# One level of Strassen's algorithm in the second FFN, in two phases over supers of 768 tokens

**Trace summary.** The page is one execution under the profiler, slowest core; times in us unless marked ns, Lnnn a source line. Parts: engine busy times, 40 slices in busy tenths (PEclk is TensorE's granted clock), DMA queues, the critical chain, the costliest instruction groups (busy, mean ns, idle before and its releaser), DMA issues.

```text
span 1740.7 us, 20666 instructions
## 1 busy us (share of the span) xinstructions
PE 1706.3 (98%) x7776; PEld 1399.5 (80%) x7776; DVE 754.9 (43%) x1746; ACT 748.4 (43%) x1945; POOL 70.4 (4%) x64
## 2 busy tenths in 40 slices
PE   4899999999999999999999999999999999999999
PEld 3678888888888888888888888888888888888887
DVE  7676565566555555644433222222222222222222
ACT  5566555555555555555555322222222222222222
POOL 1120000000000000000022100000000000000000
PEclk9999999999999999999999999999999999999999
DMA  4342112121211211010033101010101010101000
GB/s 161 109 132 68 39 37 72 35 72 37 72 35 37 72 46 60 24 37 31 1 121 97 49 7 42 7 43 7 42 7 43 7 42 7 43 7 43 7 19 25
DMA packets 42853, 80.00 MB, mean 46 GB/s; under 512 B 4864, under 2 KB 4864, under 8 KB 42752
## 3 DMA queue, kind: packets, MB, share of 16 engines
q1 hardware_dynamic: 42752, 78.66, 13.9%
HBM read 59.77 MB, written 18.87 MB: 45 GB/s over the span
## 4 chain that ended last, share of the span: by engine, by line
PE 95%; DVE 2%; ACT 2%; issue 0%; DMA 0%; SPq 0%; ACTq 0%; DVEq 0%
PE h_ps L347 45%; PE y_ps L388 45%; PE b_ps L305 2%; PE a_ps L323 1%; PE a_ps L324 1%; PE h_ps L313 1%; ACT y_sb L529 1%; PE h_ps L316 1%; PE h_ps L314 1%; PE h_ps L315 1%; DMA k_raw<-k 0%; ACT pT_rest L544 0%; DVE v_lo L608 0%; DVE wi_lo L188 0%; DVE g_lo L661 0%
## 5 line engine op out<-in xcount | busy, mean ns | idle before, releaser
L347 PE MATMUL h_ps<-x_hi,wi_hi 128*128 128x512 f32 x1152 | 462.5, 402 | 0.0
L347 PE MATMUL h_ps<-x_hi,wi_lo 128*128 128x512 f32 x1152 | 450.8, 391 | 0.0
L347 PE MATMUL h_ps<-x_lo,wi_hi 128*128 128x512 f32 x1152 | 449.0, 390 | 0.0
L655 DVE SCALAR_TENSOR_TENSOR g_full<-h_ps,g_full 128x512 f32<-128x512 f32 x144 | 99.6, 692 | 471.1 <-ACT g_full L495 471.1
L495 ACT ACTIVATE g_full<-h_ps 128x512 f32<-128x512 f32 x144 | 86.1, 598 | 458.8 <-PE h_ps L347 458.8
L661 DVE TENSOR_TENSOR g_lo<-g_full,g_hi 128x512 fp32r<-128x512 f32 x288 | 199.3, 692 | 180.9 <-ACT g_hi L505 179.1
L505 ACT ACTIVATE g_hi<-g_full 128x512 fp32r<-128x512 f32 x288 | 182.3, 633 | 199.0 <-DVE g_full L655 109.1
L347 PEld LDWEIGHTS h_ps<-x_hi,wi_lo 128*128 128x128 f32 x1152 | 216.7, 188 | 48.3
L347 PEld LDWEIGHTS h_ps<-x_hi,wi_hi 128*128 128x128 f32 x1152 | 216.7, 188 | 43.5
L347 PEld LDWEIGHTS h_ps<-x_lo,wi_hi 128*128 128x128 f32 x1152 | 217.2, 189 | 42.1
L388 PE MATMUL y_ps<-g_hi,wo_hi 128*128 128x512 f32 x576 | 235.4, 409 | 0.0
(11 more groups left out here) (87 smaller groups left out, 1529.6 us busy)
## 6 DMA issues: line engine op xcount, KB each, us to landing
k_raw<-k SPq DMA_DIRECT2D x32, 288.0 KB, 2.8
y_dram<-y_sb SPq DMA_DIRECT2D x36, 256.0 KB, 2.3
stage<-y_dram SPq DMA_DIRECT2D x36, 256.0 KB, 3.5
out<-y_sb SPq DMA_DIRECT2D x36, 256.0 KB, 2.4
q_sb<-q SPq DMA_DIRECT2D x34, 256.0 KB, 3.0
v_raw<-v SPq DMA_DIRECT2D x32, 256.0 KB, 2.8
stage<-moe_w_in SPq DMA_DIRECT2D x32, 256.0 KB, 2.6
stage<-moe_w_out SPq DMA_DIRECT2D x32, 256.0 KB, 2.9
```

Source lines behind the costliest of these rows:

```text
L347: last = mm(h_ps[g % 2][:, :], w[:, j, cols], x[:, kt, :], start=n == 0, stop=n == 3 * KT - 1)
L655: vec.scalar_tensor_tensor(g_full[:, :], h_ps[g % 2][:, :], 0.0, g_full[:, :], ALU.max, ALU.mult).then_inc(g_made, 1)
```

**Starting point.**

- median of 3 runs: 1742.92 us (1742.22 to 1742.93)
- the profiled execution, its own time: 1742.56 us
- its span: 1740.7 us
- granted TensorE clock, mean: 1.0
- PE busy: 1706.3 us (98%), 7776 products
- PEld busy: 1399.5 us (80%)
- DVE busy: 754.9 us (43%)
- ACT busy: 748.4 us (43%)
- POOL busy: 70.4 us (4%)
- chain that ended last: PE 95%, DVE 2%, ACT 2%

**Task.**

```python
def _attn_ref(q, k, v):                  # q, k, v: (8, 8, 576, 64)
    k_p = k.reshape(B, H, Sp, 8, D).mean(axis=3)
    v_p = v.reshape(B, H, Sp, 8, D).mean(axis=3)
    scores = (1.0 / np.sqrt(D)) * np.matmul(q, k_p.transpose(0, 1, 3, 2))
    scores = scores - np.max(scores, axis=-1, keepdims=True)
    attn = np.exp(scores)
    attn = attn / (np.sum(attn, axis=-1, keepdims=True) + 1e-09)
    return np.matmul(attn, v_p)

def _moe_ref(x, w_in, w_out):            # first FFN: 4608 tokens, 512 -> 2048 -> 512
    h = x @ w_in
    return np.where(h >= 1, h, np.where(h <= -1, 0.0, (h + 1) ** 2 / 4)) @ w_out

def _moe2_ref(x, w_in, w_out):           # second FFN: 4608 tokens, 512 -> 2048 -> 512
    r = np.maximum(x @ w_in, 0.0)
    return (r * r) @ w_out
```

**Patch.** The first FFN and the attention stay as they are. The second FFN becomes two passes over all tokens, with the activated hidden values stored to a DRAM tensor (g_dram) between them. Each pass multiplies matrices as 2 x 2 blocks by Strassen's algorithm in its form with seven block products: seven forms of the weights (four blocks and sums of them), seven forms of the tokens, and sums of the seven results. A super is 768 tokens, cut into halves of H = 384, and each TensorE product has 384 columns.

In phase one a pair p (0 to 7) holds 128 hidden features of either half of the 2048. For a pair, seven block products of 6 TensorE products each go into three banks x, y and v. ScalarE copies the first product out (p1), VectorE makes u2, u3 and the results c22, c21 and c12 out of the banks, three of the products are accumulated on top of a bank that has been read before, and the four squared results are stored. The forms of the next super's tokens (sums by VectorE, high parts by ScalarE, low parts by VectorE) are made in pairs 3 to 7, the weight forms by GpSimd and ScalarE in the first FFN's last chunk and the first four pairs.

In phase two a super has 28 blocks (seven forms by four pieces of the hidden dimension), each with 12 TensorE products, 6 for each m of 0 and 1. The forms of g are made block by block in a ring of seven (16 of 28 need a sum). The output is written transposed, and transposed again on the host. SBUF is laid out by fixed addresses, and buffers of the stages overlap. The first FFN's products are the same as before.

The diff, cut to its core (in order: sizes and banks, TensorE, ScalarE, VectorE; g_st are the four result tiles of a pair, stored by SyncE):

```diff
+    SUPERS = 6
+    H = NC * N // SUPERS // 2
+    JP = NF // 2
+    PAIRS2 = SUPERS * JP
+    XRING, GRING, OUTS = 10, 7, 5
+    UNITS2 = 28
+    END2 = SUPERS * UNITS2
...
+        x_ps, yy_ps, v_ps = [h_ps[0], h_ps[1]], [a_ps, y_ps[0]], [b_ps, y_ps[1]]
+        xb_ps, yb_ps, vb_ps = [y_ps[2], y_ps[3]], [b_ps, h_ps[1]], [h_ps[0], a_ps]
...
+            def product(bank, n, i, form, begin):
+                f = 3 + 7 * (n // JP) + i
+                w, x = wf[:, n % JP, :, form, :], xf[:, f % XRING]
+                if n % JP == 0:
+                    pe.wait_ge(xf_ready, f - 2)
+                last = None
+                for k in range(2):
+                    cols = slice(k * P, (k + 1) * P)
+                    for h, (a, b) in enumerate(((0, 0), (0, 1), (1, 0))):
+                        last = mm(bank[:, 0:H], w[:, a, cols], x[:, b, k, :], skip_group_check=True,
+                                  start=begin and k == 0 and h == 0, stop=i >= 4 and k == 1 and h == 2)
+                last.then_inc(product_done, 1)
+            def pair2(n):
+                x, y, v = x_ps[n % 2], yy_ps[n % 2], v_ps[n % 2]
+                if n < JP:
+                    pe.wait_ge(wf_ready, 2 * n + 2)
+                if n == 1:
+                    pe.wait_ge(y_taken, 4 * NC - 2)
+                if n >= 2:
+                    pe.wait_ge(r11_made, n - 1)
+                product(x, n, 0, 0, True)
+                if n >= 2:
+                    pe.wait_ge(c21_made, n - 1)
+                product(y, n, 1, 4, True)
+                if n >= 2:
+                    pe.wait_ge(c12_made, n - 1)
+                product(v, n, 2, 3, True)
+                pe.wait_ge(u2_made, n + 1)
+                product(y, n, 3, 5, False)
+                pe.wait_ge(p1_ready, n + 1)
+                product(x, n, 4, 1, False)
+                pe.wait_ge(u3_made, n + 1)
+                product(y, n, 5, 2, False)
+                pe.wait_ge(c22_made, n + 1)
+                product(v, n, 6, 6, False)
...
+            def bank_free(s, q, m):
...
+                if q == 3:
+                    pe.wait_ge(u2_taken, 2 * s + m + 1)
...
+            def unit2(n, m):
+                s, r = divmod(n, UNITS2)
+                q, k2 = divmod(r, 4)
+                bank = (xb_ps, vb_ps, yb_ps, yb_ps, yb_ps, vb_ps, xb_ps)[q][m]
+                if k2 == 0:
+                    bank_free(s, q, m)
+                if m == 0:
+                    if s == 0:
+                        pe.wait_ge(f_ready, 2 * q + k2 // 2 + 1)
+                    pe.wait_ge(gf_ready, n + 1)
+                x, cols = gf[n % GRING], slice(m * P, (m + 1) * P)
+                last = None
+                for k in range(2):
+                    for h, (w, b) in enumerate(((f_hi, 0), (f_hi, 1), (f_lo, 0))):
+                        last = mm(bank[:, 0:H], w[q][:, 2 * k2 + k, cols], x[:, b, k, :], skip_group_check=True,
+                                  start=q < 3 and k2 == 0 and k == 0 and h == 0,
+                                  stop=q >= 4 and k2 == 3 and k == 1 and h == 2)
+                last.then_inc(m_done[m], 1)
...
+            for b in range(END2 // 2):
+                for m in range(2):
+                    unit2(2 * b, m)
+                    unit2(2 * b + 1, m)
...
+            def first_forms(p):
+                act.wait_ge(h_full, w1_used(14 * (p + 1)))
+                if p in (4, 5):
+                    act.wait_ge(xf_ready, 7)
+                act.wait_ge(wr_in[p % 2], 16 * (p // 2 + 1))
+                nc.scalar.activation(wf[:, p, 0, 0:3, :], wr[p % 2][:, 0:3, :], ACT.Copy).then_inc(wf_hi, 1)
+                act.wait_ge(ws_made, 4 * p + 4)
+                nc.scalar.activation(wf[:, p, 0, 3:7, :], ws[:, :, :], ACT.Copy).then_inc(wf_hi, 1)
...
+                act.wait_ge(product_done, 7 * n + 1)
+                if n:
+                    act.wait_ge(c21_made, n)
+                nc.scalar.activation(p1[:, :], x[:, 0:H], ACT.Copy).then_inc(p1_ready, 1)
...
+                if s == 0 and p < 4:
+                    first_forms(4 + p)
+                if s + 1 < SUPERS:
+                    for at_pair, forms in ((4, (0, 1)), (5, (2,)), (7, (3, 4, 5, 6))):
+                        if p == at_pair:
+                            for i in forms:
+                                tokens2_high(s + 1, i)
...
+                act.wait_ge(product_done, 7 * n + 5)
...
+                nc.scalar.activation(g[0][:, :], x[:, 0:H], ACT.Relu).then_inc(r11_made, 1)
...
+            def tokens2_low(s, i):
+                f = 3 + 7 * s + i
+                raw, t = x_raws[s > 0], x_ts[s > 0]
+                dve.wait_ge(xf_hi, 7 * s + i + 1)
+                src = (raw[:, 0], t[:, 1], t[:, 0], raw[:, 1], raw[:, 3], t[:, 1], raw[:, 2])[i]
+                vec.tensor_tensor(xf[:, f % XRING, 1], src, xf[:, f % XRING, 0].bitcast(F32), ALU.subtract)\
+                    .then_inc(xf_ready, 1)
...
+            def c12(n):
+                g = g_st[n % 2]
+                dve.wait_ge(product_done, 7 * n + 7)
+                if n >= 2:
+                    dve.wait_ge(g_out[n % 2][1], 16 * (n // 2))
+                vec.tensor_tensor(g[1][:, :], v_ps[n % 2][:, 0:H], u2[:, :], ALU.add).then_inc(c12_made, 1)
+                dve.wait_ge(c12_made, n + 1)
+                vec.scalar_tensor_tensor(g[1][:, :], g[1][:, :], 0.0, g[1][:, :], ALU.max, ALU.mult)\
+                    .then_inc(g12_ready, 1)
...
+            def pair2(n):
+                s, p = divmod(n, JP)
+                y, v, g = yy_ps[n % 2], v_ps[n % 2], g_st[n % 2]
+                more = s + 1 < SUPERS
+                if n:
+                    c12(n - 1)
+                if p == 0:
+                    tokens2_low(s, 5)
+                if p == 3 and more:
+                    tokens2_sum(s + 1, 1)
+                if p == 4 and more:
+                    tokens2_low(s + 1, 0)
+                if p == 5 and more:
+                    tokens2_low(s + 1, 2)
+                if p == 6 and more:
+                    tokens2_sum(s + 1, 4)
+                dve.wait_ge(product_done, 7 * n + 2)
+                dve.wait_ge(p1_ready, n + 1)
+                vec.tensor_tensor(u2[:, :], y[:, 0:H], p1[:, :], ALU.add).then_inc(u2_made, 1)
+                if p == 0:
+                    tokens2_low(s, 6)
...
+                if p == 4 and more:
+                    tokens2_low(s + 1, 1)
+                if p == 5 and more:
+                    tokens2_sum(s + 1, 3)
+                if p == 7 and more:
+                    tokens2_low(s + 1, 3)
...
+                dve.wait_ge(product_done, 7 * n + 4)
+                vec.tensor_tensor(u3[:, :], y[:, 0:H], p1[:, :], ALU.add).then_inc(u3_made, 1)
+                dve.wait_ge(u3_made, n + 1)
...
+                vec.tensor_tensor(g[3][:, :], v[:, 0:H], u3[:, :], ALU.add).then_inc(c22_made, 1)
+                dve.wait_ge(c22_made, n + 1)
+                vec.scalar_tensor_tensor(g[3][:, :], g[3][:, :], 0.0, g[3][:, :], ALU.max, ALU.mult)\
+                    .then_inc(g22_ready, 1)
+                dve.wait_ge(product_done, 7 * n + 6)
+                if n >= 2:
+                    dve.wait_ge(g_out[n % 2][2], 16 * (n // 2))
+                vec.tensor_tensor(g[2][:, :], y[:, 0:H], p1[:, :], ALU.add).then_inc(c21_made, 1)
...
+            def block_low(n):
+                s, r = divmod(n, UNITS2)
+                q, k2 = divmod(r, 4)
+                rows = slice(2 * k2, 2 * k2 + 2)
+                src = {3: b1[1 - s % 2], 5: b22, 6: b21}.get(q, b1[s % 2])
+                dve.wait_ge(gf_hi, n + 1)
+                vec.tensor_tensor(gf[n % GRING][:, 1], src[:, rows, :], gf[n % GRING][:, 0].bitcast(F32),
+                                  ALU.subtract).then_inc(gf_ready, 1)
...
+            def second_evict(s, q, m):
+                dve.wait_ge(m_done[m], s * UNITS2 + 4 * q + 4)
+                if q == 2:
+                    dve.wait_ge(p1_taken, 2 * s + m + 1)
+                    vec.tensor_tensor(u2_b[m][:, :], yb_ps[m][:, 0:H], p1_b[m][:, :], ALU.add)\
+                        .then_inc(u2_taken, 1)
+                    return
...
+            for n in range(3, END2 + 4):
+                for ahead in (4, 5) if n == 3 else (n + 2,):
+                    if ahead < END2 and 1 <= ahead % UNITS2 // 4 <= 4:
+                        block_sum(ahead)
+                if n < END2:
+                    block_low(n)
+                if n >= 6 and n % 4 in (2, 3):
+                    s, q = divmod(n // 4 - 1, 7)
+                    if 2 <= q <= 5:
+                        second_evict(s, q, n % 4 - 2)
```

More of the change, by code:

```diff
@@ L60, in attention_then_two_ffns @@
[L60 to L69, removed]
@@ new lines, in attention_then_two_ffns @@
+        g_lo = [at(f"g_lo{n}", 192 + 2 * n, [P, N], F32R) for n in range(2)]
+        g_full = at("g_full", 196, [P, N])
+        y_sb = [at(f"y_sb{n}", 198 + 2 * n, [P, 512]) for n in range(YBUF)]
```

(187 more changed lines are left out.)

405 lines of the change are left out of this document (305 added, 100 removed).

**Forecast.** The prediction took TensorE's issue of products to bound the second FFN: 1742.9 us less 784 for the old products, plus 702 for the new ones and 26 of waits, gave 1687 us, range 1664 to 1715 us.

**Outcome.** The kernel now needs 2.7% less time.

The changed kernel takes 1694.75 us (median of 4 runs, 1693.65 to 1696.46) against 1742.93 us for the kernel before (median of 4 runs, 1742.22 to 1743.14): a ratio of 0.9725, 95% interval 0.9708 to 0.9742, 48.2 us less. The profiled execution took 1694.85 us, its span 1693.1 us.

The account below looks back on a forecast made before the run.

Parts of the forecast that it names:

- That TensorE's issue is the bound: Second FFN: TensorE issues without gaps; 3456 products of 512 columns, 784 us, give way to 4032 of 384.
- The rate of 384-column products: Second FFN: 0.173 to 0.177 us per product, so 698 to 714 us if TensorE never waits.
- That VectorE's operations would take 0.56 us for 384 elements and 0.96 us for 768, and fit: Both phases: VectorE's work fits, 5.2 us in 7.3 per pair and 48 us in 58 per 28 blocks.
- Waits where token forms are made: Phase one, pairs 4 and 5: VectorE awaits ScalarE's copy before u2, next product about 1 us late; 12 us for five supers.
- The wait of 0.4 us in pair 0: Phase one, pair 0 of each super: a small wait counted with pairs 4 and 5 in some 2.4 us per super.
- 3 us for weight forms: Phase one, first pairs: ScalarE awaits weight forms from GpSimd, 3 us added.
- 3 us in the last super of phase one: Last super of phase one: 3 us of waits added, no cause named.
- 4 us elsewhere: Rest of the second FFN: 4 us of waits added, no place named.
- 4 us between the phases: Passage from phase one to phase two: 4 us of waits added, no cause named.
- The strongest rival: Hand-overs on the same bank stall every pair and block group: 84 us in phase one, 17 in two, about 1760 us; slower 0.03.

**Why the prediction was right, and where a term was off.**

The main cause of the outcome is the eighth block product that TensorE no longer issues. With one block product issued twice, so that there are eight again, the kernel took 1770.4 us; with seven it takes 1694.75 us. At eight, the two-phase staging is 28 us slower than the kernel before (1742.4 us as timed beside it): 4608 products of 384 columns take 15 us more than 3456 of 512, because a product costs about 0.013 us beyond its columns at 2.4 GHz (0.2267 us against 0.2133 for 512, 0.1733 against 0.160 for 384), and 11 us of lateness (what TensorE's starts lie above 0.1733 us per product) and 1 us at the seam of the two FFNs come on top. Leaving out the eighth takes 576 x 0.1733 = 100 us off and uncovers 24 us of waits. The net is 48 us.

- **That TensorE's issue is the bound** (3456 products at 0.227 us give way to 4032): right. Outside a few places TensorE issued without a gap, in five of six supers of phase two for instance, where its lateness is 0.
- **The rate of 384-column products, 0.173 to 0.177 us, read from three products in the attention part and from the 512-column rate**: right, at the lower end; 1086 products took 188 us. With 702 us in the sum against 698.7 us, it was 3 us high.
- **That VectorE's operations would take 0.56 us for 384 elements and 0.96 us for 768, and fit**: right when it works alone (0.56 and 0.95 us), wrong beside GpSimd, below.
- **Waits where token forms are made, 12 us, because VectorE waits for ScalarE's copy ahead of u2**: the mechanism is right, the size nearly so. Each of these waits makes TensorE just under 1 us late, and there are eight in supers 2 to 5, 7.8 us. With VectorE's token operations one place later all of these vanished, the first super's waits shrank by 2.7 us, and the kernel took 1684.2 us, 10.5 us less. The wait of 0.4 us in pair 0 did not occur.
- **3 us for weight forms that ScalarE awaits from GpSimd in the first pairs**: too small, and in the main for another reason. Lateness was 7.3 us in pairs 4 and 5, some 2 us of it the token waits above, and 1.9 us before them. ScalarE stood 5.7 us for the last weight block's load, which SyncE issues behind the stores of pair 2, and then 2.3 us for GpSimd's sums, and the token copy had to stand behind that. TensorE then stood for 4.8 us, and its next products came 0.32 us apart, at a granted clock of 0.50 from 995 to 997 us, which cost 1.4 us more. With that load issued sooner the kernel took 1690.4 us, 4.3 us less.
- **3 us in the last super of phase one**: the size is right, 2.9 us with small ones from elsewhere, but no cause had been named for it. In the trace VectorE's operations ahead of u2 and u3 are lengthened there beside GpSimd's, one from 0.95 to 2.69 us; no run tested this part by itself.
- **4 us elsewhere**: too much. What is left over is 1.0 us at the seam of the two FFNs.
- **4 us between the phases**: this is the step that failed. VectorE's wait for the last stores of phase one does make TensorE 2.6 us late, but the first super of phase two was late by 15.5 us. The other 13 us come from contention between VectorE and GpSimd, 1.5 us of them from the lower granted clock behind one of the waits: VectorE's subtractions with both inputs in SBUF took 3.1 us in place of 0.95 us while GpSimd made weight forms. With those GpSimd operations left out (TensorE used the high part in place of the low one, so that it issued as many products) this super was late by 4.4 us and the kernel took 1683.2 us, 11.5 us less; with 48 short GpSimd operations put into a super that had been undisturbed, it took 1704.4 us, 9.6 us more. I had checked that each engine's own work fits in time and had not asked whether two engines can work at once.

The Trainium skill, page "SBUF — State Buffer", section "SBUF: two separate sides", says that VectorE and GpSimd share a port pair, taken for a whole instruction, when VectorE's operation has two SBUF inputs and GpSimd's reads SBUF too, and that "the other fully blocks". The traces agree: the two engines took turns, a VectorE operation of 0.95 us ended 2.2 us later beside 1024-element ones of GpSimd and 0.5 us later beside 256-element ones, in both cases 0.8 us after the GpSimd operation beside it, and the operation with a PSUM input kept its 0.54 us.

The waits were forecast at 26 us and came to 36.4 us, 35.4 us of lateness and 1.0 us at the seam. The sum erred by 10 us there and by 3 us the other way in the rate, so 1687 us stood against 1694.75 us. That the time still lay inside the range of 1664 to 1715 us is owed to the range's width, as nothing in the sum stood for the contention. The strongest rival, hand-overs that stall in every pair, did not come about: three edits together (those GpSimd operations left out, VectorE's token operations later, the weight block loaded sooner) that leave every hand-over in place brought the time to 1668.9 us, with 9.7 us of lateness left.

**What to carry to other kernels.**

Where TensorE's issue is the bound, price a change by products times the spacing that the trace shows for that width, and then look for the waits one queue position at a time: an operation that waits for another engine's copy, put ahead of one that TensorE waits for, costs TensorE a wait each time, and moving it one place later cost nothing here. Before side work goes to GpSimd, look at what VectorE does in those microseconds, above all with both inputs in SBUF: in this kernel six operations in the wrong stretch cost 11.5 us, and the stores between the phases 2.6 us. When a change trades fewer columns for more products, charge the cost per product, here 0.013 us or 15 us over the second FFN.

**What the hardware showed that was not expected.**

- GpSimd and VectorE took strict turns. VectorE's 768-element operation went from 0.95 to 3.1 us beside GpSimd operations of 1024 elements, and to 1.48 us beside ones of 256 elements; 32 of these GpSimd operations in a row took 44.09 us, 1.4 us from one to the next, where 256-element operations took 0.74 us at 986 us, so GpSimd is slowed as well. In these two cases the longer GpSimd's single operation, the longer each of VectorE's was delayed.
- A weight load is recorded with 0.188 us while products follow each other every 0.173 us (1086 of each in 188 us). By these records loads overlap each other as well as the products, and their recorded duration sets no floor at this width.
- After TensorE had stood for 4.8 us the granted clock was 0.50, that is 1.2 GHz, and the next nine products or so came 0.32 us apart. In phase two's first super a wait of 3.4 us that ended at 1356.2 us was followed by such products as well, while one of the same length that ended at 1340.5 us was followed by products 0.173 us apart at a granted clock of 1.00. So a wait can cost more than its own length, and not each one does.
